# Two experts' half-full last slots share one extra fp32 slot, each on 64 columns of the array

### What is the reference?

```python
# a linear attention, then a dense two-layer block, give x of (2, 768, 384); then, for every token:
fresh_e = int(np.argmax(logits[b, s]))
e = fresh_e if s == 0 or local_gate[b, s] < 0.5 else prev_e      # sticky routing, top 1 of E = 8
p = softmax(logits[b, s])                                        # (1e-9 added to the sum)
h = np.maximum(x[b, s] @ w1[e], 0.0)                             # w1: (8, 384, 1024)
out[b, s] = p[e] * (h @ w2[e])                                   # w2: (8, 1024, 384)
```

### What was edited?

The number of slots that always run goes from 12 to 10, and a nineteenth slot, fp32, runs after the others. VectorE marks the experts that have at least two slots and whose last slot is at most half full; a small product with `upto` numbers them, and the first two are taken. The last slot of each is struck from the list of slots (`ends` and `slot_v`), and their rows are sent to the extra slot, those of the second expert 64 lanes further. For the extra slot w1 and w2 of both experts are loaded again, as they are, into the stage, and each product is done as two matmuls: one for 64 columns of the array with the first expert's weights, one for the other 64 with the second's. Its gathered rows are transposed during slot 1. If there are no two such experts, the extra slot still runs.

```diff
-LIVE = NT - NEARLY
+LIVE = NT - NEARLY - 2
+SLOTS = NSLOT + 1
 @@ sync: weights of the pair
+            for j in range(2 * EP):
+                e, n = (E - 2, F2 // EP) if j < EP else (E - 1, DM)
+                for i in range(2):
+                    sp.wait_ge(e_hi[j % EP], EP * e + i + 1)
+                    sp.wait_ge(e_lo[j % EP], EP * e + i + 1)
+                    sp.dma_start(pair_w(j, i).rearrange("p (a c) -> p a c", c=n), chosen_src(pair[i], j)).then_inc(s_pw[j], 16)
 @@ tensor: routing
+            pe.wait_ge(rt_v, RT_ELIG)
+            pe.matmul(bk[7][0:BE, 256:257], const("upto", BE), elig, start=True, stop=True).then_inc(rt_p, 1)
...
+            early_hidden(1, 1, range(5, 8))
+            pe.wait_ge(rt_v, RT_PAIR)
+            pe.matmul(bk[7][:, 260:264], ones_p, pair_in, start=True, stop=True).then_inc(rt_p, 1)
+            early_hidden(1, 1, range(8, PASSES))
+            pe.wait_ge(rt_v, RT_ENDED)
             pe.matmul(bk[1][0:1, 0:NSLOT], const("named", BE), ended, start=True, stop=True)
             pe.matmul(bk[1][0:1, NSLOT:2 * NSLOT], const("last", BE), ended, start=True, stop=True).then_inc(rt_p, 1)
-            early_hidden(1, 1, range(5, PASSES))
 @@ tensor: the extra slot
+            def turn_pair():                      # in slot 1
+                pe.wait_ge(s_xp, 16)
+                for k in range(KD):
+                    mm = pe.transpose(bk[7][:, k * P:(k + 1) * P], xp[:, k * P:(k + 1) * P], ident)
+                mm.then_inc(pairT_mm, 1)
+            def pair_hidden(half):
+                pe.wait_ge(pairT_ready, 1)
+                pe.wait_ge(s_pw[half], 32)
+                for k in range(KD):
+                    for i, rows in enumerate(HALVES):
+                        mm = pe.matmul(bk[2 + half][rows, :], xp[:, k * P:(k + 1) * P][:, rows],
+                                       pair_w(half, i)[:, k * 512:(k + 1) * 512], start=k == 0, stop=k == KD - 1)
+                mm.then_inc(pair_he_mm, 1)
+            def pair_turn(half):
+                pe.wait_ge(pair_he_ready, half + 1)
+                for f in range(4):
+                    at = (4 * half + f) * P
+                    mm = pe.transpose(bk[4 + half][:, f * P:(f + 1) * P], he[:, at:at + P], ident)
+                mm.then_inc(pair_heT_mm, 1)
+            def pair_out():
+                for f in range(KF2):
+                    if f % 4 == 0:
+                        pe.wait_ge((pair_heT_v, pair_heT_a)[f // 4], 1)
+                        pe.wait_ge(s_pw[EP + f // 4], 32)
+                    for i, rows in enumerate(HALVES):
+                        mm = pe.matmul(bk[7][rows, 0:DM], heT_e[:, f, rows],
+                                       pair_w(EP + f // 4, i)[:, f % 4 * DM:(f % 4 + 1) * DM],
+                                       start=f == 0, stop=f == KF2 - 1)
+                mm.then_inc(pair_ye_mm, 1)
...
             live_slots(pe, slot)
+            for half in range(2):
+                pair_hidden(half)
+            for half in range(2):
+                pair_turn(half)
+            pair_out()
 @@ vector: routing (wait numbers and table widths follow)
+            rt(dve.memset(ones_p, 1.0), False)
+            rt(dve.scalar_tensor_tensor(elig, n_slots, float(P), base, ALU.mult, ALU.subtract))
+            rt(dve.tensor_scalar(elig, elig, float(P // 2), const("b0", BE), ALU.is_ge, ALU.mult))
+            rt(dve.scalar_tensor_tensor(elig, n_slots, 2.0, elig, ALU.is_ge, ALU.mult))
...
+            rt(dve.scalar_tensor_tensor(sel_a, before, 1.0, elig, ALU.is_equal, ALU.mult), False)
+            rt(dve.scalar_tensor_tensor(sel_b, before, 2.0, elig, ALU.is_equal, ALU.mult), False)
+            rt(dve.tensor_scalar(taken_e, before, 2.0, None, ALU.min))
+            for i, sel in enumerate((sel_a, sel_b)):
+                rt(dve.scalar_tensor_tensor(pair_in[:, i:i + 1], ends, -1.0 - NOWHERE, sel, ALU.add, ALU.mult), False)
+                rt(dve.tensor_tensor(pair_in[:, 2 + i:3 + i], sel, const("ecol", BE), ALU.mult), False)
+            rt(dve.tensor_tensor(ends, ends, taken_e, ALU.subtract))
+            rt(dve.tensor_scalar(ended, const("slot", BE), ends[:, 0:1], None, ALU.is_ge))
...
+            dve.wait_ge(rt_p, RP_PAIR)
+            rt(dve.tensor_scalar(pair_v, bk[7][:, 260:262], float(NOWHERE), None, ALU.add))
+            rt(dve.scalar_tensor_tensor(slot_v, const("slot"), pair_v[:, 0:1], const("slot"), ALU.is_ge, ALU.add), False)
+            rt(dve.tensor_scalar(is_b, slot_f, pair_v[:, 1:2], None, ALU.is_equal))
+            rt(dve.scalar_tensor_tensor(slot_v, slot_v, pair_v[:, 1:2], slot_v, ALU.is_ge, ALU.add), False)
+            rt(dve.scalar_tensor_tensor(slot_hot[:, :, NSLOT], slot_f, pair_v[:, 0:1], is_b, ALU.is_equal, ALU.add), False)
+            rt(dve.scalar_tensor_tensor(lane_to, is_b, float(P // 2), lane_f, ALU.mult, ALU.add))
```

More of the change, by code:

```diff
@@ L38 @@
 NSLOT = NT + E - NEARLY
-LIVE = NT - NEARLY
+LIVE = NT - NEARLY - 2
+SLOTS = NSLOT + 1
+NOWHERE = 99
 SKIP = 4096
@@ L60 @@
 HI_DONE = {0: 1, 1: 2, 2: 3, 4: 4}
-LATE = 9472 + 256 + 1024 - 5 * 384
+LATE = 9472 + 256 + 1024 - 5 * 384 + 88
 XR = 5
@@ L72, in const_columns @@
               ("tile", NT), ("lane", NT), ("expert", E), ("same", BE), ("before", BE), ("upto", BE),
-              ("first", BE), ("owner", B), ("ecol", 1), ("thresh", NT), ("named", 1), ("last", 1), ("one", 1), ("notfirst", NT)]
+              ("first", BE), ("b0", 1), ("owner", B), ("ecol", 1), ("thresh", NT), ("named", 1), ("last", 1), ("one", 1), ("notfirst", NT)]
     at, out = 0, {}
@@ L105, in const_array @@
     put("first", (b_[:, None] == 0) & (e_[:, None] == e_[None, :]) & (b_[None, :] == 1))
+    put("b0", (b_ == 0)[:, None])
     put("owner", np.where(b_[:, None] == np.arange(B)[None, :], (e_ - E)[:, None], 99))
@@ L207, in build_program @@
         xg = [sb(f"xg{i}", [P, DM], F32R) for i in range(XR)]
+        xp = sb("xp", [P, DM])
         ident_r = sb("ident_r", [P, P], F32R)
@@ L242, in build_program @@
         lane_hot = late([NT, P // 2]).rearrange("p a b -> p (a b)").bitcast(BF16).rearrange("p (t l) -> p t l", l=P)
-        slot_hot = late([NT, NSLOT])
-        carried = late([5, NT, NSLOT + 1]).rearrange("p c t s -> p (c t s)").bitcast(BF16)
-        carried = carried.rearrange("p (c t s) -> p c t s", c=10, t=NT)[:, 0:5, :, 0:NSLOT]
+        slot_hot = late([NT, SLOTS])
+        carried = late([5, NT, SLOTS]).rearrange("p c t s -> p (c t s)").bitcast(BF16)
+        carried = carried.rearrange("p (c t s) -> p c t s", c=10, t=NT)[:, 0:5, :, :]
         p_hi16 = late([3, NT]).rearrange("p c t -> p (c t)").bitcast(BF16)[:, 0:3 * NT].rearrange("p (c t) -> p c t", c=3)
[L248 to L251, removed]
+        got = late([2, SLOTS])
+        p_got, p_slot = late([3, SLOTS]), late([SLOTS])
+        empty, take_f, put_f = (late([SLOTS]) for _ in range(3))
+        take, give = late([SLOTS], P, U32), late([SLOTS], P, U32)
+        elig, sel_a, sel_b, taken_e = (late([1], BE) for _ in range(4))
+        pair_in, ones_p = late([4], BE), late([P], BE)
+        pair_v, slot_v = late([2]), late([NSLOT])
+        is_b, lane_to = late([NT]), late([NT])
+        pair_i = late([2], 1, I32)
         yo = [late([DM]) for _ in range(2)]
@@ L321, in build_program @@
         ident_ready = sem("ident_ready")
+        s_xp, s_outp, pairT_mm, pairT_ready, pair_he_mm, pair_he_ready = sems(
+            "s_xp s_outp pairT_mm pairT_ready pair_he_mm pair_he_ready")
+        pair_heT_mm, pair_heT_v, pair_heT_a, pair_ye_mm, pair_yo_ready = sems(
+            "pair_heT_mm pair_heT_v pair_heT_a pair_ye_mm pair_yo_ready")
+        s_pw = [sem(f"s_pw{i}") for i in range(2 * EP)]
         xeT_mm, xeT_ready, hee_mm, hee_ready, heeT_mm, heeT_ready, yee_mm, yoe_ready = sems(
@@ L361, in e_stage, with pair_w @@
             return x[:, bass.ds(h, 1), j * F1:(j + 1) * F1].rearrange("p h c -> p (h c)")
+        def pair_w(j, i):
+            return e_stage(1 if j < EP else 0, 2 * (j % EP) + i)
         def e_at(b, which, j):
@@ L528, in _ @@
             sp.wait_ge(rt_v, RT_PARTS)
+            pair = [sp.value_load(pair_i[0:1, i:i + 1], min_val=0, max_val=E - 1) for i in range(2)]
+            for j in range(2 * EP):
[4 more added lines that the diff above has]
+                    sp.dma_start(pair_w(j, i).rearrange("p (a c) -> p a c", c=n), chosen_src(pair[i], j)).then_inc(s_pw[j], 16)
             landed = [sp.value_load(n_out_i[0:1, u:u + 1], min_val=8 * LIVE, max_val=8 * NSLOT) for u in range(2)]
@@ L533, in _ @@
                 sp.wait_ge(s_out[u], landed[u])
+            sp.wait_ge(s_outp, 16)
         @block.gpsimd
@@ L682, in _ @@
                 gather(s)
+            pool.indirect_dma_start(xp[:], None, x2_dram,
+                                    bass.IndirectOffsetOnAxis(take[:, NSLOT:SLOTS], 0)).then_inc(s_xp, 16)
             pool.wait_ge(rt_v, RT_TABLES)
@@ L686, in _ @@
             live_slots(pool, slot)
+            pool.wait_ge(pair_yo_ready, 1)
```

(73 more changed lines are left out.)

### Where does the old version spend its time?

How to read it: one execution, slowest core, us unless ns; L and a number is a source line. 1 busy time by engine, 2 the same in 40 slices (tenths; PEclk the granted TensorE clock), 3 DMA queues, 4 the chain that set the end, 5 groups by cost and what they waited for, 6 DMA issues and landing times.

```text
span 378.8 us, 9526 instructions
## 1 busy us (share of the span) xinstructions
PE 366.1 (97%) x3388; PEld 336.5 (89%) x3388; DVE 289.5 (76%) x634; ACT 157.9 (42%) x284; POOL 138.8 (37%) x114
## 2 busy tenths in 40 slices
PE   8999999999999999999999999999999999999992
PEld 5889998999999999999999765899999999999981
DVE  7899899787999897889878878899636853647440
ACT  6547303314221331431444363478525852555520
POOL 2999793831670480100004006413332233223231
PEclk9999999999999999999999999999999999999998
DMA  7999704400801420500038457799985197101111
GB/s 204 329 321 292 244 22 115 113 22 22 223 2 42 137 84 22 189 3 21 22 110 281 123 186 254 280 332 287 386 298 174 49 319 266 34 22 47 23 47 43
DMA packets 32927, 56.75 MB, mean 150 GB/s; under 512 B 3293, under 2 KB 20483, under 8 KB 32752
## 3 DMA queue, kind: packets, MB, share of 16 engines
q1 hardware_dynamic: 30576, 49.84, 40.9%
q0 software_dynamic: 2304, 6.30, 5.5%
HBM read 51.41 MB, written 5.51 MB: 150 GB/s over the span
## 4 chain that ended last, share of the span: by engine, by line
PE 87%; DVE 8%; issue 2%; ACT 1%; DMA 1%; POOL 0%; SPq 0%; DVEq 0%; POOLq 0%; ACTq 0%
PE bank L1066 18%; PE bank L952 6%; PE bank L954 6%; PE bank L953 6%; PE bank L1380 5%; PE bank L1408 5%; PE bank L1416 5%; PE bank L1412 5%; PE bank L1384 5%; PE bank L1387 5%; PE bank L1397 3%; PE bank L969 3%; PE bank L1310 2%; PE bank L1000 2%; PE bank L990 2%
## 5 line engine op out<-in xcount | busy, mean ns | idle before, releaser
L1066 PE MATMUL bank<-xnT_hi,parts 128*128 128x256 f32 x432 | 64.8, 286 | 0.3 <-ACT xnT_hi L737 0.2
L1731 DVE SCALAR_TENSOR_TENSOR stage<-stage 128x384 f32<-128x384 f32 x81 | 61.1, 801 | 0.8 <-DMA stage<-in_gate_rows 0.7
L1066 PEld LDWEIGHTS bank<-xnT_hi,parts 128*128 128x128 f32 x432 | 56.8, 191 | 1.6 <-ACT xnT_hi L737 0.5
L744 ACT ACTIVATE parts<-bank 128x512 fp32r<-128x512 f32 x36 | 21.4, 595 | 87.0 <-PE bank L1066 86.9
L678 POOL DMA_INDIRECT out_y<-late x14 | 20.3, 1451 | 90.7 <-DVE late L2023 90.7
L952 PE MATMUL bank<-parts 128*128 128x384 f32 x144 | 49.3, 343 | 0.0
L954 PE MATMUL bank<-parts 128*128 128x384 f32 x144 | 48.2, 335 | 0.0
L953 PE MATMUL bank<-parts 128*128 128x384 f32 x144 | 48.1, 334 | 0.0
L826 ACT ACTIVATE parts<-stage (+1 forms) x32 | 46.1, 1487 | 1.3 <-DVE late L1971 1.3
L1992 DVE TENSOR_TENSOR parts<-stage,parts x24 | 41.1, 1754 | 4.1 <-ACT parts L826 3.1
L1066 PE MATMUL bank<-xnT_lo,parts 128*128 128x256 f32 x216 | 37.4, 283 | 0.0
(11 more groups left out here) (266 smaller groups left out, 732.0 us busy)
## 6 DMA issues: line engine op xcount, KB each, us to landing
stage<-in_w SPq DMA_DIRECT2D x36, 768.0 KB, 8.0
stage<-in_w_ch SPq DMA_DIRECT2D x6, 768.0 KB, 9.2
arena<-in_k_t SPq DMA_DIRECT2D x12, 224.0 KB, 4.8
arena<-in_r_t SPq DMA_DIRECT2D x12, 224.0 KB, 4.1
arena<-in_v_rows SPq DMA_DIRECT2D x12, 192.0 KB, 4.7
arena<-in_k_rows SPq DMA_DIRECT2D x12, 192.0 KB, 4.1
x_rows<-stage SPq DMA_DIRECT2D x12, 192.0 KB, 1.9
arena<-in_r_rows SPq DMA_DIRECT2D x10, 192.0 KB, 3.5
```

What stands on the lines that cost most here:

```text
L744: act.activation(hT_hi[:, 2 * q:2 * q + 2, :].rearrange("p a t -> p (a t)"), bk[6 + q % 2][:], ACT.Relu).then_inc(h_hi_ready, 1)
L1066: mm = pe.matmul(acc, w[:, k, at], x[:, k, :], start=start and k == 0, stop=stop and k == KD - 1, skip_group_check=first and q == 0)
L1731: dve.scalar_tensor_tensor(spent[n % NSPENT], x2[t % 2], 1.0, wgr[e], ALU.mult, ALU.mult, accum_out=lg[:, t, e:e + 1]).then_inc(s_spent, 1)
```

### How long did it take before?

| what | value |
|---|---|
| time, median of 3 runs | 380.94 us (380.83 to 381.09) |
| the profiled execution, own time / span | 380.62 us / 378.8 us |
| TensorE busy | 366.1 us, 97% of the span |
| VectorE / ScalarE / GpSimd busy | 289.5 / 157.9 / 138.8 us |
| chain that ended last, by engine | TensorE 87%, VectorE 8%, issue 2% |
| main slots that ran (scatter instructions of the main slots) | 14 |

### Did it help?

New time over old: 0.991, so faster.

The changed kernel takes 377.63 us (375.72 to 378.49, 5 runs) against 380.94 us: ratio 0.991 with a 95% interval of 0.988 to 0.994, so it is faster by 0.9%. Timed again later beside the experiments it took 376.86 us against 380.51 us, 0.991 (0.988 to 0.994). The profiled execution took 375.72 us, with a span of 373.9 us, 4.9 us less than that of before.

What follows compares the result with a forecast made beforehand. TensorE was taken to bound the expert stage, busy for all 9.46 us of a main slot. 18.9 us saved by two slots less 15.0 us added gave 3.9 us faster: 377.0 us, range 375.0 to 380.0.

Steps and rivals of the forecast that it cites:

- That two slots go: Expert stage: at least two experts qualify, slots fall from 14 to 12, and 18.9 us leave the path.
- about 45 and 30 rows: Last main slots: scatter rows estimated from rounded GB/s, some 45 in one slot and about 30 in the very last.
- That the halves run side by side: Extra slot's fp32 products: the two column halves overlap, so w1 and w2 cost 5.6 us each.
- the step on which the sign hung: Extra slot's products: halves one after the other would add 11.2 us, kernel about 388 us; chance of slower 0.12.
- 5.6 us for each: Extra slot: w2 as 8 times 0.70 us, w1 as 6 times 0.93 us, with halves side by side.
- The transposes and the evictions that nothing hides: Extra slot: eleven transposes add 1.2 us, unhidden evictions about 1.0 us.
- The routing: Routing's VectorE chain, for which TensorE waits: some ten more operations at 0.1 to 0.2 us each, 1.6 us in all.
- The second load of weights: Extra slot's weights, 6.3 MB: should be hidden, w2 having a whole slot and the w1 products to land in.

### Why was the prediction right?

The forecast was 377.0 us, 3.9 us faster, in a range of 375.0 to 380.0 us, and the kernel takes 377.63 us, 3.3 us faster (ratio 0.991, 0.988 to 0.994). The main cause is the one named: two whole slots of the expert stage, 9.46 us of TensorE each, are replaced by one fp32 slot whose own work is 12.5 us, because the two experts' matmuls run on the two halves of the array at the same time.

**That two slots go.** It was read from the bytes per second of the last slots that two experts' last slots were at most half full. 12 main slots ran instead of 14. The forecast counted about 45 and 30 rows in the two; the extra slot's scatter moved 0.12 MB, some 80 rows of 1536 bytes, though no trace says whether they are of the same two experts. With the merging switched off and all else kept, the kernel took 396.4 us, and the main slots in its trace 18.96 us more: the two are worth what was summed, 18.9 us.

**That the halves run side by side.** This was the step on which the sign hung, and it was argued from small 64-column products elsewhere in the kernel. With both experts' matmuls put on the same 64 columns the two stretches took 10.5 us each instead of 5.4, and the kernel 386.4 us, slower than before. The forecast of 5.6 us for each was right within 0.3 us. The Trainium skill, page TensorEngine Tiling (Array Packing), section Overview, gives up to 2 times for a dimension of at most 64; 1.95 was measured here, for fp32 and 384 and 512 columns.

**The transposes and the evictions that nothing hides**, forecast at 2.2 us, took 1.7 us: 0.33 us in slot 1 and 1.36 us between the two products.

**The routing**, forecast at 1.6 us for some ten more operations of VectorE on its path, took 1.2 us. Twelve of the new operations fell where it used to wait for TensorE, and cost nothing; the six on the table of slots, with a short wait for TensorE's new product ahead of them, make the 1.2 us.

**The second load of weights.** It was held to be hidden, and was. A main slot takes 9.44 us with it and 9.44 us without. It has less to spare than two slots' time: where two more main slots were left out, TensorE stood still for 2.4 us for it, ahead of and between the products by w2.

**What the forecast missed** were two terms of opposite sign. That they nearly cancel, +2.3 us against -1.8 us, is luck, and it keeps the total close. The terms that the forecast did name come to 5.5 us saved in the trace, not 3.9 us: 19.2 us for the slots, less 10.8 us for the products, 1.7 us and 1.2 us. First, 2.3 us in which TensorE stands still ahead of the extra slot. The list of slots is unrolled to 18 with a branch at each; only 12 run, and what comes next lies behind the code of the other six. Ending the list in the code at the twelfth, which does the same work for this input, closed that gap and brought the kernel to 373.1 us against 376.9 us beside it; 2.7 us of these 3.8 us show in the traces, and the rest is open. The Trainium skill, page Runtime: NRT & Kernel Launch, section Instruction fetch mechanics, says that a taken branch whose target isn't among the blocks already fetched stalls the engine until the block has come; the gap agrees, and so do the instruction packets that landed in it, one to three in each of the four traces with the jump. No run took the jump without the fetch, so that part is not shown.

Second, the tail behind the last product is 5.5 us instead of 7.3 us. Every kernel that ends with the extra slot had 5.3 to 5.9 us, and the one without it 7.2 us. The whole difference lies behind GpSimd's last scatter, which lands 4.2 us after its issue before and 2.4 us after it now. The traces point to the same jump: the scatter issued last ahead of the jump takes 4.0 to 4.4 us in all six traces that have one (the kernel before, the changed one twice, and those with the products on the same columns, without merging and without the extra slot), and 2.5 us in the kernel whose list of slots ends in the code. Before, that scatter was the last of the program and its landing was waited for; now it lands while TensorE computes the extra slot. This isn't proof: other scatters, beside other transfers, took 2.3 to 7.6 us, only one trace has the twelfth slot without the jump, and how the jump would delay a landing isn't shown; in the tail of the kernel before, packets of the instruction queues land too, and in that of the changed kernel none does.

**Why the profiled execution, at 375.7 us, is faster than the median of 377.6** isn't settled. One possible cause is the clock: after a gap of 2.5 us in the kernel without merging, the granted clock had fallen to 0.5, and the w1 products took 6.8 us instead of 5.4. In the changed kernel itself the executions with a mean clock of 0.992 to 0.994 took 1.8 us more than those with 0.997 or more. That they are the ones in which the clock falls in this gap is possible, but no trace of one was seen. The other is the stages ahead of the routing, which in the eight traces ended up to 3.0 us apart.

### What carries over to other kernels?

Where a stage works in whole tiles and TensorE is its limit, two half-full tiles with different weights can share one: a pair of 64-column fp32 matmuls took the time of one, and the gain is the two slots less everything the shared one exposes, so price its evictions, its start and its tail as well as its products. When unrolled work ends early by a branch, ask what lies behind it in the code, and whether the engine that sets the end has to jump there: here that cost 2.3 us, more than the 1.2 us that the routing added. If the engine that issues the last transfer has such a jump too, work behind it may hide the late landing: the tail was 1.8 us shorter here. Whether halves overlap is read from the busy time of a group, never from the mean time of one instruction.

### What was not expected of the hardware?

The jump over code that doesn't run left TensorE idle for 2.3 to 2.5 us in each of the four traces that had it (2.27, 2.35, 2.39, 2.50), whether four slots or six were skipped. In one of them, with the gap of 2.50 us, the granted clock fell to half by its end; in the others it stayed at full. And the scatter that GpSimd issued last ahead of the jump took 4.0 to 4.4 us to land in six traces, against 2.5 us in the one with the jump taken out.
